# A padded stage 1, spread folds and weight splits, and the gate's low half ahead of the low halves of x in a fused transform and two-layer kernel

**Trace summary.** The page is one execution under the profiler, slowest core; times in us unless marked ns, Lnnn a source line. Parts: engine busy times, 40 slices in busy tenths (PEclk is TensorE's granted clock), DMA queues, the critical chain, the costliest instruction groups (busy, mean ns, idle before and its releaser), DMA issues.

```text
span 1084.4 us, 17823 instructions
## 1 busy us (share of the span) xinstructions
PE 1031.7 (95%) x6056; PEld 886.0 (82%) x6056; DVE 780.8 (72%) x1458; ACT 518.0 (48%) x912; POOL 246.4 (23%) x196
## 2 busy tenths in 40 slices
PE   7957679999999999999999999999999999999997
PEld 2435458888888898898898888888889889889897
DVE  3268687787787787787787787787787787787732
ACT  2343455554454454454454454454454454454443
POOL 0000002222222222222222222222222222222243
PEclk9989999999999999999999999999999999999999
DMA  9534132020010010010010010010010010000000
GB/s 259 168 114 126 48 88 74 3 53 2 4 51 0 4 49 0 5 48 0 5 48 0 5 46 0 5 48 0 5 48 0 5 48 0 5 19 2 1 20 18
DMA packets 25051, 38.59 MB, mean 36 GB/s; under 512 B 3407, under 2 KB 16474, under 8 KB 25022
## 3 DMA queue, kind: packets, MB, share of 16 engines
q1 hardware_dynamic: 25022, 38.22, 12.6%
HBM read 25.74 MB, written 12.47 MB: 35 GB/s over the span
## 4 chain that ended last, share of the span: by engine, by line
PE 86%; DVE 8%; issue 3%; ACT 2%; DMA 1%; SPq 0%; ACTq 0%; DVEq 0%
PE p_h L392 21%; PE p_y2a L392 14%; PE p_y2b L392 14%; PE p_eo L392 12%; PE p_y1a L392 12%; PE p_y1b L392 12%; DVE h L804 2%; DVE g_lo L779 2%; PE p_so L392 1%; PE p_se L392 1%; DMA alternating_sums<-m_row 1%; DVE e_full L798 1%; DVE x_eo L737 1%; ACT a L660 0%; DVE xo_lo L768 0%
## 5 line engine op out<-in xcount | busy, mean ns | idle before, releaser
L370 POOL TENSOR_TENSOR g_lo<-g,g_hi 128x512 fp32r<-128x512 f32 (+1 forms) x192 | 246.2, 1282 | 831.9 <-DVE g_lo L779 805.5
L669 ACT ACTIVATE g<-p_h 128x512 f32<-128x512 f32 (+1 forms) x184 | 109.8, 597 | 256.9 <-PE p_h L392 256.9
L798 DVE SCALAR_TENSOR_TENSOR e_full<-xm,w1m,p_eo 128x256 f32<-128x256 f32 x183 | 87.8, 480 | 192.2 <-PE p_eo L392 192.1
L676 ACT CAST g_hi<-g 128x512 fp32r<-128x512 f32 (+1 forms) x192 | 118.6, 618 | 195.6 <-DVE g L785 195.6
L822 DVE SCALAR_TENSOR_TENSOR h<-a,h 128x512 f32<-128x512 f32 x192 | 161.2, 840 | 0.0
L392 PE MATMUL p_h<-y_hi,wi_hi 128*128 128x512 f32 (+1 forms) x368 | 143.0, 389 | 0.8 <-ACT y_hi L703 0.8
L660 ACT ACTIVATE a<-h,half 128x512 f32<-128x512 f32 x192 | 138.4, 721 | 10.7 <-DVE h L816 10.7
L392 PE MATMUL p_h<-y_hi,wi_lo 128*128 128x512 f32 (+1 forms) x368 | 143.5, 390 | 0.0
L804 DVE TENSOR_TENSOR h<-h,a 128x512 f32<-128x512 f32 x192 | 131.5, 685 | 16.4 <-ACT a L660 16.4
L392 PE MATMUL p_h<-y_lo,wi_hi 128*128 128x512 f32 (+1 forms) x368 | 141.4, 390 | 0.0
L785 DVE TENSOR_TENSOR g<-p_h,g 128x512 f32<-128x512 f32 (+1 forms) x184 | 125.7, 683 | 17.6 <-ACT g L669 17.6
(11 more groups left out here) (134 smaller groups left out, 2134.7 us busy)
## 6 DMA issues: line engine op xcount, KB each, us to landing
stage_scratch<-s SPq DMA_DIRECT2D x16, 384.0 KB, 3.0
z<-stage_scratch SPq DMA_DIRECT2D x24, 256.0 KB, 3.5
out<-y_out SPq DMA_DIRECT2D x46, 128.0 KB, 2.3
x_raw<-x SPq DMA_DIRECT2D x16, 320.0 KB
tw<-twid SPq DMA_DIRECT2D x24, 128.0 KB, 3.2
wi_raw<-w_in SPq DMA_DIRECT2D x4, 512.0 KB, 7.0
wo_raw<-w_out SPq DMA_DIRECT2D x4, 512.0 KB, 10.0
wraw<-w_in SPq DMA_DIRECT2D x4, 512.0 KB, 4.3
```

The lines of the kernel that those rows point to most:

```text
L370: nc.gpsimd.tensor_tensor(g2_lo[l2 % 2][:, 0:w], g2[l2 % 2][:, 0:w], f32(g2_hi[l2 % 2][:, 0:w]), ALU.subtract).then_inc(g2_lo_done, 1)
L669: nc.scalar.mul(g2[n2 % 2][:, 0:w], h2_bank(n2)[:, 0:w], 0.01).then_inc(leak_done, 1)
L676: nc.scalar.copy(g2_hi[n2 % 2][:, 0:w], g2[n2 % 2][:, 0:w]).then_inc(g2_hi_done, 1)
L798: nc.vector.scalar_tensor_tensor(e_full[n % 2][:], xm[:], w1m[:, f:f + 1], eo_bank(n)[:, 0:PAIRS], ALU.mult, ALU.add).then_inc(e_done, 1)
```

**Timings so far.**

| what | before |
|---|---|
| time, median of 3 runs | 1088.7 us (1085.99 to 1089.15) |
| time of the profiled execution | 1086.21 us |
| its span | 1084.4 us |
| TensorE busy | 1031.7 us, 95% |
| VectorE busy | 780.8 us, 72% |
| ScalarE busy | 518.0 us, 48% |
| GpSimd busy | 246.4 us, 23% |
| TensorE's waits for g_lo, whole span | 13.6 us in 23 waits |
| of these in the first 280 us | 9.7 us in 14 waits |

**Task.**

```python
X = np.fft.fft(x, axis=1)
X = np.fft.fft(X, axis=2)
x = X.real.reshape(6016, 256)
# layer 1
h = x @ w_in
g = np.where(h >= 1, h, np.where(h <= -1, 0.0, (h + 1) ** 2 / 4))
x = g @ w_out
# layer 2
h = x @ w_in2
g = np.maximum(0.01 * h, h)
out = g @ w_out2
```

**Patch.**

- `f_raw` (stage 1's matrix) is padded from 94 x 96 to 128 x 128, and `x_eo` from 94 to 128 partitions; GpSimd zeroes partitions 64 and up of each `x_eo` first. The matmul is then 128*128.
- Folds 2 and 3 go one half at a time into slots 1, 2, 4 and 6 and use the banks `p_se` and `p_so`; the splits of `w_out` go to slots 5, 9 and 13 (before: 2, 5, 7).
- In slots up to 19 TensorE runs stage 1 and the fold after `hidden1` and ahead of `sum1`; ScalarE copies a chunk at the end of the same slot and no longer at the start of the next.
- VectorE's splits of layer 2's weights are cut in two, one half in each of two slots; the first of them moves from slot 16 to 15.
- In a tile's first slot VectorE runs the maximum and `split_g1` ahead of `split_x1`.

```diff
--- before.py
+++ after.py
...
 LOOPS = TILES - 3
-W2_SLOT = {16: 0, 17: 1, 19: 2, 21: 3, 23: 4, 25: 5, 27: 6, 29: 7}
+W2_SLOT = {15: 0, 17: 1, 19: 2, 21: 3, 23: 4, 25: 5, 27: 6, 29: 7}
+FOLD_SLOT = {1: (2, 0), 2: (2, 1), 4: (3, 0), 6: (3, 1)}
+WO_SLOT = {5: 1, 9: 2, 13: 3}
 SLOTS = UNITS + LAG_B2
...
         NB = 2 * R2
-        f_raw = sb("f_raw", [NB, 96], F32)
-        m_row = sb("m_row", [1, 512], F32)
-        s1 = [sb(f"s1_{i}", [96, 2, 512], F32) for i in range(2)]
-
         early = ExitStack()
         x_raw = [sb(f"x_raw{i}", [NB, CH, D], F32, early) for i in range(RING)]
-        x_eo = [sb(f"x_eo{i}", [NB, CH, D], F32, early) for i in range(2)]
+        x_eo = [sb(f"x_eo{i}", [P, CH, D], F32, early) for i in range(2)]
         c_raw = sb("c_raw", [P, 2, CW], F32, early)
         wi_raw, wo_raw = sb("wi_raw", [P, 2, FF], F32, early), sb("wo_raw", [P, FB, D], F32, early)
-        x_eo += [sb(f"x_eo{i}", [NB, CH, D], F32, early) for i in range(2, RING)]
-        s1 += [sb(f"s1_{i}", [96, 2, 512], F32, early) for i in range(2, RING)]
+        x_eo += [sb("x_eo2", [P, CH, D], F32, early)]
+        f_raw = sb("f_raw", [P, P], F32, early)
+        s1 = [sb(f"s1_{i}", [96, 2, 512], F32, early) for i in range(RING)]
+        x_eo += [sb("x_eo3", [P, CH, D], F32, early)]
+        m_row = sb("m_row", [1, 512], F32, early)
         early.close()
...
         x_in = [sem(f"x_in{b}") for b in range(RING)]
-        x_edge, x_even, x_odd = sem("x_edge"), sem("x_even"), sem("x_odd")
+        x_pad, x_edge, x_even, x_odd = sem("x_pad"), sem("x_edge"), sem("x_even"), sem("x_odd")
         st1_done, s1_copied = sem("st1_done"), sem("s1_copied")
...
-        p_fold = [[p_se, p_so], [p_eo, p_h2], p_y1, p_y2]
+        p_fold = [[p_se, p_so], [p_eo, p_h2]]
         odd_mask = c_raw[:, 0, 2 * P:CW]
...
-            return p_fold[t][kind][:].rearrange("q (p i) -> q i p", i=4)
+            return p_fold[t == 1][kind][:].rearrange("q (p i) -> q i p", i=4)
...
                 if job > 1:
-                    sp.wait_ge(w2_lo_done, job - 1)
+                    sp.wait_ge(w2_lo_done, 2 * (job - 1))
                 sp.dma_start(w2_raw(job), w2_dram(job)).then_inc(w2_in[job % 2], 16)
...
             def slot(g, j, bt):
-                if g in (1, 3):
-                    t = 2 + g // 2
-                    store_m(t)
+                if FOLD_SLOT.get(g - 1, (0, 0))[1] == 1:
+                    store_m(FOLD_SLOT[g - 1][0])
                 c = batch1_chunk(g, 3)
...
                     store_stage1(c)
-                if g in (2, 4):
-                    load_m(1 + g // 2)
+                if FOLD_SLOT.get(g - 2, (0, 0))[1] == 1:
+                    load_m(FOLD_SLOT[g - 2][0])
                 if g in (8, 10):
                     load_w2(g // 2 - 4)
-                if w2_job(g - 1) is not None and w2_job(g - 1) + 2 < 8:
-                    load_w2(w2_job(g - 1) + 2)
+                if w2_job(g - 2) is not None and w2_job(g - 2) + 2 < 8:
+                    load_w2(w2_job(g - 2) + 2)
                 q = half_tile(g, 5, 6)
...
         def _(pool):
+            for b in range(RING):
+                nc.gpsimd.memset(x_eo[b][R1:P, :, :], 0.0).then_inc(x_pad, 1)
+
             def split_g2(l2, j):
...
                     rows = slice(2 * a, 2 * a + 2)
-                    last = mm((p_y1 if c < NCH and c % 2 == 0 else p_y2)[a][0:96, :], f_raw[:],
+                    last = mm((p_y1 if c < NCH and c % 2 == 0 else p_y2)[a][:], f_raw[:],
                               x_eo[s1_buf(c)][:, rows, :].rearrange("p n d -> p (n d)"), start=True, stop=True)
...
-            def fold_w(t):
-                if t == 0:
+            def fold_w(t, kind):
+                if t == 0 and kind == 0:
                     pe.wait_ge(c_in, 16)
-                pe.wait_ge(wi_in[t], 16)
-                for kind in range(2):
-                    cols = slice(kind * P, (kind + 1) * P)
-                    for k in range(2):
-                        last = mm(p_fold[t][kind][:], c_raw[:, k, cols], wi_raw[:, k, t * 512:(t + 1) * 512],
-                                  start=(k == 0), stop=(k == 1))
-                    last.then_inc(fold_done, 1)
+                if kind == 0:
+                    pe.wait_ge(wi_in[t], 16)
+                if t == 2 and kind == 0:
+                    pe.wait_ge(x1_lo_done, 1)
+                    pe.wait_ge(xm_in, 16)
+                elif t == 3:
+                    pe.wait_ge(fold_lo, 5 + kind)
+                cols = slice(kind * P, (kind + 1) * P)
+                for k in range(2):
+                    last = mm(p_fold[t == 1][kind][:], c_raw[:, k, cols], wi_raw[:, k, t * 512:(t + 1) * 512],
+                              start=(k == 0), stop=(k == 1))
+                last.then_inc(fold_done, 1)
...
                 stage1(c)
-            fold_w(0)
-            fold_w(1)
+            for t in range(2):
+                for kind in range(2):
+                    fold_w(t, kind)
...
                     pe.wait_ge(x1_lo_done, tile)
+                    if isinstance(tile, int) and tile == 1:
+                        pe.wait_ge(fold_lo, 2 * QUARTERS)
                     if isinstance(tile, int):
...
                     if n2 < FB and f % 4 == 0 and isinstance(j, int):
-                        pe.wait_ge(w2_lo_done, f // 2 + 1)
+                        pe.wait_ge(w2_lo_done, f + 2)
                     if n2 == 0:
...
                         pe.wait_ge(wo_lo_done, f // 4 + 1)
-                    if n == 0:
-                        pe.wait_ge(fold_lo, 6)
                     if f == 0 and n > 0:
...
                     if n2 < FB and f % 4 == 0:
-                        pe.wait_ge(w2_lo_done, f // 2 + 2)
+                        pe.wait_ge(w2_lo_done, f + 4)
                     if n2 == 0:
...
-                for stage in ([hidden2, hidden1, sum1, next_tile] if g <= LAG_A2 else
-                              [hidden2, sum1, sum2, next_tile, hidden1]):
-                    stage(g, j)
-                if g < 2:
-                    fold_w(2 + g)
-                c = batch1_chunk(g, 3)
-                if c is not None:
-                    if c == NCH:
-                        pe.wait_ge(fold_lo, 2 * QUARTERS)
-                    stage1(c)
+                if g <= LAG_A2:
+                    hidden2(g, j)
+                    hidden1(g, j)
+                    if batch1_chunk(g, 3) is not None:
+                        stage1(batch1_chunk(g, 3))
+                    if g in FOLD_SLOT:
+                        fold_w(*FOLD_SLOT[g])
+                    sum1(g, j)
+                    next_tile(g, j)
+                else:
+                    hidden2(g, j)
+                    sum1(g, j)
+                    sum2(g, j)
+                    next_tile(g, j)
+                    hidden1(g, j)
...
                 act.wait_ge(x_in[c % RING], 32 * (c // RING) + 32)
-                if c >= RING:
+                if c < RING:
+                    act.wait_ge(x_pad, c + 1)
+                else:
                     act.wait_ge(st1_done, c - 1 if c > NCH else c - RING + 1)
-                nc.scalar.copy(x_eo[s1_buf(c)][:, :, 0:D:P], x_raw[c % RING][:, :, 0:D:P]).then_inc(x_edge, 1)
+                nc.scalar.copy(x_eo[s1_buf(c)][0:NB, :, 0:D:P], x_raw[c % RING][:, :, 0:D:P]).then_inc(x_edge, 1)
...
-            def fold_out(t):
-                act.wait_ge(fold_done, 2 * t + 1)
-                nc.scalar.copy(quarter(w1e_hi, t), folded(t, 0)).then_inc(fold_hi, 1)
-                act.wait_ge(fold_done, 2 * t + 2)
-                nc.scalar.mul(quarter(w1o_hi, t), folded(t, 1), odd_mask).then_inc(fold_hi, 1)
-                if t > 0:
-                    act.wait_ge(m_out, 16 * t)
-                nc.scalar.copy(m_row[:], p_fold[t][1][0:1, :]).then_inc(m_done, 1)
+            def fold_out(t, kind):
+                act.wait_ge(fold_done, 2 * t + kind + 1)
+                if kind == 0:
+                    nc.scalar.copy(quarter(w1e_hi, t), folded(t, 0)).then_inc(fold_hi, 1)
+                else:
+                    nc.scalar.mul(quarter(w1o_hi, t), folded(t, 1), odd_mask).then_inc(fold_hi, 1)
+                    if t > 0:
+                        act.wait_ge(m_out, 16 * t)
+                    nc.scalar.copy(m_row[:], p_fold[t == 1][1][0:1, :]).then_inc(m_done, 1)
...
                 copy_stage1(c)
-            fold_out(0)
+            for kind in range(2):
+                fold_out(0, kind)
             split_wo(0)
-            fold_out(1)
+            for kind in range(2):
+                fold_out(1, kind)
...
                 act.wait_ge(w2_in[job % 2], 16 * (job // 2 + 1))
+                if job == 3:
+                    for b in range(2):
+                        act.wait_ge(s1_out[b], 16 * (NCH // RING + NCH // 2))
                 nc.scalar.copy(w2_part(job, True), w2_raw(job)).then_inc(w2_hi_done, 1)
...
                 m, l, n2 = g - 2, g - LAG_B1, g - LAG_A2
```

(69 more changed lines are left out.)

**Estimate beforehand.** The prediction took a loop through ScalarE's copy of stage 1 to bound the start, with TensorE almost without gaps over most of the span. 9 + 4 + 3 + 1 = 17 us gave 1071.7, forecast as 1072 us, range 1063 to 1081.

**Outcome.** Change in run time: -2.5%.

| | before | changed |
|---|---|---|
| median | 1087.36 us of 4 runs | 1060.38 us of 4 runs (1057.88 to 1061.0) |
| ratio to before | | 0.9745, 95% interval 0.9727 to 0.9763 |
| profiled execution, span | 1086.21, 1084.4 us | 1057.88, 1056.1 us |

What follows compares the result with a forecast made beforehand.

Steps and rivals of the forecast that it cites:

- the loop: Start, batch 1's stage 1 woven in: waiting and copying through ScalarE holds the pace, one turn 9.60 us per two slots.
- the folds at 4 us net: First slots: TensorE's 6.3 us wait for the fold of quarters 2 and 3 goes, folds fill other slots; 4 us net.
- the low half at 3: Each later tile's first slot: gate's low half no longer behind x's two; 3.9 us of waits after the start, worth 3.
- the splits at 1: The finer weight splits may give 1 us.
- the padding at nothing: Stage 1 padded to 128*128 costs nothing: 1.72 against 1.71 us a bank, first buffer zeroed near 3 us, before x lands.
- 1.2 us a turn, 9 in all: Start: stage 1 ahead of the first sum, copy at slot's end; eight turns gain about 1.2 us each, some 9 us.
- a chunk's stage 1: In the remaining ScalarE loop at the start, stage 1 was counted at 3.45 us of a turn's 8.4 us.
- the loop sum: Start, changed order: hidden product, stage 1, two copies, activation, VectorE's work and hand-overs make a turn of 8.4 us.
- The range: Whole kernel: 1063 to 1081 us around a forecast of 1072 us.

**Why the prediction named the direction and missed the size.**

**The main cause.** The change made the kernel 27.0 us faster (1087.36 to 1060.38) because it removed stops and half-pace stretches of TensorE in the first 200 us: of the 28.8 us by which the profiled execution's last hidden block starts earlier, 22.5 are won by block 17, at 118 us. No one part is all of it. Taken back one at a time from the changed kernel, the parts cost: the folds spread over four slots 11.6 us, the gate's low half ahead of those of x 8.1, stage 1 ahead of the sum 8.0, the padded stage 1 5.8, the halved splits of layer 2's weights 4.7. That is 38.2 us. (By the ratios to the kernel before in the same rounds they are 10.6, 7.3, 7.1, 5.8 and 5.4, together 36.1, so each is good to about 1 us.) Against it stands a cost that the change brought unseen: the new layout put buffers at addresses where layer 2's matmuls run slower, 4.9 us in all, since with 384 unused bytes ahead of them the kernel took 1055.5 us. The other 6 us were not traced to a cause; a part may cost more taken back alone, when what the others need lies behind it.

**The step that failed** is the pricing around the loop, not the loop: the forecast put the folds at 4 us net, the low half at 3, the splits at 1 and the padding at nothing, where the runs showed 11.6, 8.1, 4.7 and 5.8, and it had no term for the 4.9 us that the new addresses cost. Three of these prices were read from the list of TensorE's waits or from less, and that list leaves out what follows a wait.

**What bounds the start: right.** The forecast said that a loop through ScalarE's copy of stage 1, ahead of the activation that the next low half needs, sets 9.60 us for two slots, and that the new order saves 1.2 us a turn, 9 in all. With the copy and stage 1 alone put back, a turn was again 9.60 us and the kernel 8.0 us slower. A term in it was wrong: a chunk's stage 1 was put at 3.45 us, which is the pace ahead of the slots; in the slots two products at 0.87 take 1.73, and the chain that showed the 9.60 us had the 0.87 in it. With the right one the loop sum comes to 6.7 and not 8.4. The measured turns were 7.1 and 7.7 us in the two without a weight split and 9.6 to 10.3 with one, 9.0 on average: the splits, and not the loop, held most turns (argued from where the long turns lie, not tried), and that the 9 us came out near the 8.0 is in part luck: two errors met in one good number.

**The padding costs nothing: right, but it also gains nothing: wrong.** The forecast took the padding to be free, since a fold's bank took 1.72 us and stage 1's 1.71. It delays nothing: the first product starts at 6.99 us where it started at 6.97. A fold's bank holds two products and stage 1's one (x4 beside x2 in the timeline), so the 94*96 products ran at half the pace of the 128*128 ones, 27 us long and without a gap, and TensorE's 100% busy there hid it. With the matmul's shape alone put back, the pace stayed at 1.71 us and the kernel took 5.8 us more. The half pace is that of the lower of TensorE's two levels, 1.2 of 2.4 GHz: a 128*128 product, 0.86 us at a granted clock of 1.00, took 1.70 us at 25.4 us of the changed kernel, where the clock reads 0.50. The column reads 1.00 in the first 34 us of the kernel before all the same, but it shows 1.00 also where the trace has no record of the clock, and the records begin with the first rise: at 35.5 us in the kernel before and at 35.2 with the shape put back, within the fold, and at 11.5 us in the changed kernel. The Trainium skill, page "TensorE: Matmul & The Clock Gate", section "Part 1: The HAM clock gate", says that an idle array is held at 1.2 GHz and sustained activity releases it to 2.4. The trace agrees for the 128*128 products, which reach 0.86 us after two and a half, and not for the 94*96 ones, which follow each other without a gap just as well and never do; the measurement decides. Whether the rows or the columns make the difference was not tried. The same 94*96 products ran at 0.86 us in the slots, between 128*128 ones, so the shape is not slow in itself.

**Not all of that pace came through.** After six chunks, all but the first two and a half products at full pace, TensorE ran dry: ScalarE waited 5.3 us for a store of stage 1 to free its buffer, with the DMA engines busy throughout (a share of 1.01 and 1.04 from 18 to 24 us), and TensorE 4.6 us for ScalarE's edge copy behind it; then the granted clock read 0.69 and 0.74 in the next two stretches of 3 us. Sixteen products at 0.86 us would have saved 13.7 us (16 x 0.855); the fold began 4.8 us earlier (29.55 against 34.35). How soon the pace doubles differs from run to run: in six padded kernels VectorE's work on the first hidden block, where no fold stands in front, began between 43.0 and 46.0 us, in the unpadded one at 48.0, and the profiled execution of the changed kernel is its fastest one. So the start alone is worth 2 to 5 us, and the 5.8 rest on the medians.

**The folds net 4 us: too small.** The forecast took the 6.3 us wait of TensorE and subtracted what the moved folds would cost elsewhere. Put back alone they cost 11.6 us. VectorE could not begin the first hidden block until fold 2 was split, nor the second until fold 3 was, and one small row, written to memory in 7.0 us among weight loads, held ScalarE and VectorE in turn. A wait on TensorE's list names only the last piece of that. VectorE's work began 10.6 us earlier on the first hidden block and 14.5 on the second, of which 5.4 were the earlier start of the first hidden product (41.40 against 46.76), which leaves 9.1. Nor does the wait tell what came behind it: in the stop the granted clock fell to 0.50, the ten matmuls from 62.80 to 66.0 us ran at half pace, and by block 4 the lead is 16.9 us, 11.5 without the 5.4. With the folds put back TensorE was, from the first rise of its clock on, at the lower level for some 27 of the first 200 us, where it was for 7 in the changed kernel. How much of the 11.6 us is the clock's is open.

**The low half first, 3 us: too small.** The forecast took the recorded waits, 3.9 us after the start. With VectorE's low halves of x put back ahead of the gate's, and nothing else, the kernel took 8.1 us more. A recorded wait of 0.41 us stood for 0.77 us of a slot: matmuls around a stop lose their overlap, and GpSimd's low half, which waits for VectorE's, was late behind it. The trace of before had that number as well, in a first slot of 5.70 us against 4.9 of its neighbours.

**The split weights, 1 us: too small.** Whole, each split of 1.22 us pushed VectorE's next low half, TensorE stood 0.3 us by the record and 0.6 us by the slot, and the kernel took 4.7 us more.

**The range.** 9 + 4 + 3 + 1 had four terms and two missing ones, +5.8 and -4.9, that nearly cancel. That they cancel is luck. The miss of 10 us is in the terms that were there: folds, low half and splits, together 8 in the forecast and, by the 9.1 above, 0.77 x 11 = 8.5 and the 4.7 of the run, 22; part of it is lost again between them.

**What to carry to other kernels.**

Measure what a stall costs by the distance between the same instruction in neighbouring rounds, not by the list of waits: here the list showed half. Divide each matmul's time by its columns and compare shapes before calling an engine full; a product on a part of the array may run at half pace while the page says 100% busy and a clock of 1.00. When a stop of TensorE is to go, look at the granted clock behind it as well: the matmuls that follow can be at half pace, and the list of waits has nothing of it. And when a change moves buffers, test the plain shift of a few hundred bytes by itself: here it is worth 5 us, as much as the padding, and would be booked to whatever order was changed with it.

**What the runs showed of the hardware.**

- Sixteen 94*96 products of 512 columns back to back stayed at 1.71 us each; 128*128 ones of the same columns fell from 1.71 to 0.86 us in the third. The column of the granted clock reads 1.00 in both stretches, but the trace's clock records begin only with the first rise, at 35.5 us in the kernel before and at 11.5 us in the changed one.
- After stops of TensorE of 6.3 us (the kernel before, ahead of 62.8 us) and 4.6 us (the changed one, ahead of 24.35) the granted clock reads 0.50 and matmuls take twice their time: 0.21 us from start to start for 256 columns, where 0.12 is usual, and 1.70 us for a float32 product of 512, where 0.86 is.
- The same matmuls run at two paces by the place of their operands in memory. In the kernel before, 128 unused bytes a partition ahead of layer 1's output and all that follows took layer 2's first matmuls from 389 to 394 ns, a slot from 4.894 to 4.927 us and the kernel from 1086.1 to 1093.6 us; 384 bytes in the changed kernel did the reverse, 1060.4 to 1055.5. A shift of 10752 bytes, a multiple of 512, changed nothing (1059.3). Which of the shifted buffers is the one, and whether 256 or 512 bytes is the period, was not tried.
- A store of 2 KB took 7.0 us to land while weights were being loaded.
